# ScalarE drains the token products between two exps in the last step of a pair

### What does this kernel compute?

```python
scores = scale * q @ k.T                       # 4 batches, 8 heads, 576 tokens, 64 columns
scores = where(scores >= max(scores) - tau, scores, -1e9)
attn = exp(scores - max(scores)); attn /= sum(attn) + 1e-9
x = attn @ v                                   # heads side by side: 512 columns
h = relu(x.T @ w_tok1) @ w_tok2                # token layer, hidden width 256
u = x + h.T
y = u + relu(u @ w_ch1) @ w_ch2                # channel layer, hidden width 1536
h = relu(y @ w_in)                             # 1024 columns
out = (h * sigmoid(conv3(h))) @ w_out
```

### What does the change do?

`exp_unit` takes a second argument, and the drains of step 4 move into a new function. Where the step has a tile ahead (up to pair 14), they are called behind the first head's exp; otherwise they stand where they stood.

```diff
@@ -612,7 +612,7 @@
             act.wait_ge(tau_used, 2)
             nc.scalar.activation(warm[:, :], ones[:, :], ACT.Exp)
 
-            def exp_unit(unit):
+            def exp_unit(unit, between=None):
 
                 g, k, t = unit
                 i = slot_of(k, t)
@@ -623,6 +623,8 @@
                     act.wait_ge(max_done, tiles_to(g, t) + h + 1)
                     nc.scalar.activation(exps[i][:, h, :], negs[:, i, h, :], ACT.Exp,
                                          bias=neg_max[:, i, h:h + 1], scale=-1.0).then_inc(exp_done, 1)
+                    if h == 0 and between:
+                        drain_token(between)
                 heads = 2 if t < FULL else 1
                 nc.scalar.activation(thresh[:, i, 0:heads], neg_max[:, i, 0:heads], ACT.Identity,
                                      bias=tau_pos[:, 0:1]).then_inc(thr_done, 1)
@@ -731,6 +733,13 @@
             def round_first_u(i):
                 k = slice(i * KM // 2, (i + 1) * KM // 2)
                 nc.scalar.activation(uh[0][:, k, :], uy[:, 0, k, 0:CHUNK], ACT.Copy).then_inc(u_hi_first, 1)
+
+            def drain_token(at):
+                if at.hid:
+                    drain_hidden(at, 1)
+                if at.mix:
+                    drain_u(at.g - 3, 0, 1)
+                    drain_u(at.g - 3, 1, 0)
 
             def body(at):
                 g, k = at.g, at.k
@@ -753,7 +762,7 @@
                         drain_turned_probs(at, s, (1,))
                     ahead = at.unit(s + 2)
                     if ahead:
-                        exp_unit(ahead)
+                        exp_unit(ahead, at if s == 4 else None)
                     if s == 2:
                         if at.mix:
                             drain_u(g - 4, 0, 0)
@@ -773,11 +782,8 @@
                         if PAIRS <= k < PAIRS + 2:
                             unit(0, 3 * (k - PAIRS), 3 * (k - PAIRS) + 1)
                     if s == 4:
-                        if at.hid:
-                            drain_hidden(at, 1)
-                        if at.mix:
-                            drain_u(g - 3, 0, 1)
-                            drain_u(g - 3, 1, 0)
+                        if not ahead:
+                            drain_token(at)
                         if k == PAIRS:
                             unit(0, 1, 2)
```

### What did one profiled run look like?

One profiled execution on the slowest core, in us unless ns is written; L12 is line 12 of the kernel. 1 busy time (PEld: TensorE's weight loads), 2 busy tenths in 40 slices (PEclk: granted clock), 3 DMA queues, 4 the chain that ended last, 5 costly groups with the idle time before them and its releaser, 6 DMA issues.

```text
span 845.5 us, 15190 instructions
## 1 busy us (share of the span) xinstructions
PE 823.7 (97%) x5656; PEld 670.9 (79%) x5656; DVE 417.7 (49%) x829; ACT 413.3 (49%) x914; POOL 257.5 (30%) x202
## 2 busy tenths in 40 slices
PE   8989999999999998899999999999999999999998
PEld 4657777777777767788888888888899999898996
DVE  6887878878878774401211211211214819155380
ACT  5877888878878884211211211211114727265461
POOL 0251223223323224460200200110391726428170
PEclk9999999999999999999999999999999999999999
DMA  9311111111111204000000000000320010100101
GB/s 267 110 47 48 49 48 47 47 47 47 47 47 49 61 2 150 1 1 0 1 1 1 0 1 1 1 0 1 137 63 2 1 51 1 50 13 0 50 0 62
DMA packets 20906, 32.70 MB, mean 39 GB/s; under 512 B 4416, under 2 KB 11136, under 8 KB 20864
## 3 DMA queue, kind: packets, MB, share of 16 engines
q1 hardware_dynamic: 20864, 32.13, 11.8%
HBM read 27.41 MB, written 4.72 MB: 38 GB/s over the span
## 4 chain that ended last, share of the span: by engine, by line
PE 92%; DVE 3%; ACT 2%; issue 2%; DMA 1%; POOL 0%; ACTq 0%; SPq 0%; DVEq 0%; POOLq 0%
PE score L1238 17%; PE score L1353 12%; PE score L1034 7%; PE out_t L1253 4%; PE turn_y L1253 4%; PE mixed L1253 4%; PE turn_x L1253 4%; PE out_t L1129 4%; PE out_t L1338 4%; PE mixed L1129 4%; PE mixed L1181 3%; PE turn_x L1060 3%; PE turn_y L1338 3%; PE mixed L1338 3%; PE turn_x L1338 3%
## 5 line engine op out<-in xcount | busy, mean ns | idle before, releaser
L956 DVE SCALAR_TENSOR_TENSOR h<-score,h 128x512 fp32r<-128x512 f32 (+1 forms) x60 | 38.3, 638 | 243.5 <-ACT h L726 243.5
L726 ACT ACTIVATE h<-score 128x512 fp32r<-128x512 f32 (+1 forms) x60 | 33.3, 555 | 250.5 <-PE score L1238 250.5
L876 DVE TENSOR_SCALAR_CACHE_REDUCE negs<-score,neg_scale 128x576 f32<-128x576 f32 x144 | 112.7, 816 | 60.1 <-PE score L1034 44.8
L893 DVE SCALAR_TENSOR_TENSOR prob<-negs,thresh,exps 128x576 f32<-128x576 f32 x144 | 129.1, 929 | 0.3 <-ACT thresh L627 0.3
L624 ACT ACTIVATE exps<-negs,neg_max 128x576 f32<-128x576 f32 x144 | 104.7, 772 | 1.9 <-DVE negs L876 1.2
L1034 PE MATMUL score<-qk 64*128 64x288 f32 x512 | 85.6, 435 | 2.6 <-DVE negs L876 2.1
L1238 PE MATMUL score<-uh,w1l 128*128 128x512 f32 (+1 forms) x240 | 86.8, 368 | 0.0
L1238 PE MATMUL score<-uh,w1h 128*128 128x512 f32 (+1 forms) x240 | 86.8, 368 | 0.0
L1238 PE MATMUL score<-ul,w1h 128*128 128x512 f32 (+1 forms) x240 | 86.8, 368 | 0.0
L592 POOL TENSOR_TENSOR zl<-z,zh 128x512 fp32r<-128x512 f32 x32 | 54.2, 1693 | 98.7 <-ACT zh_t L814 98.7
L1034 PEld LDWEIGHTS score<-qk 64*128 64x128 f32 x512 | 47.4, 189 | 28.8 <-issue 13.7
(11 more groups left out here) (184 smaller groups left out, 1968.7 us busy)
## 6 DMA issues: line engine op xcount, KB each, us to landing
qk<-in_qk SPq DMA_DIRECT2D x16, 640.0 KB, 3.9
vm<-in_v SPq DMA_DIRECT2D x16, 320.0 KB, 4.2
result<-ostage SPq DMA_DIRECT2D x16, 256.0 KB, 2.1
w1f<-in_moe_w_ch SPq DMA_DIRECT2D x4, 768.0 KB, 10.8
w2f<-in_moe_w_ch SPq DMA_DIRECT2D x4, 768.0 KB, 7.5
wif<-in_moe_w_in SPq DMA_DIRECT2D x1, 2048.0 KB, 7.9
wof<-in_moe_w_out SPq DMA_DIRECT2D x8, 256.0 KB, 2.6
wt2f<-in_moe_w_tok SPq DMA_DIRECT2D x1, 576.0 KB, 9.4
```

The source lines that it names most:

```text
L876: nc.vector.tensor_scalar(negs[:, i, h, :].rearrange("p (c s) -> p c s", c=2), raw_of[h], neg_scale[:, 0:1], None, ALU.mult, ALU.min, accu ...
L893: nc.vector.scalar_tensor_tensor(out=prob[:, i, h * S:(h + 1) * S], in0=negs[:, i, h, :], scalar=thresh[:, i, h:h + 1], in1=exps[i][:, h, ...
L956: nc.vector.scalar_tensor_tensor(out=h3[:, n % RING, 1, 0:w], in0=hidden_banks[n % 4][:, 0:w], scalar=0.0, in1=h3[:, n % RING, 0, 0:w].bit ...
```

### How fast was the old version?

| what | value |
|---|---|
| time, median of 3 runs (lowest, highest) | 847.07 us (847.05, 848.4) |
| the profiled execution's own time | 847.35 us |
| its span in the profile | 845.5 us |
| TensorE matmul, busy | 823.7 us, 97% |
| ScalarE busy, VectorE busy | 413.3 us, 49%; 417.7 us, 49% |
| 60 to 300 us, TensorE busy in each 40 us | 39.3 to 39.5 us |
| one exp of 128x576, mean (L624) | 772 ns |
| one threshold of 128x2, mean from 60 to 300 us (L627) | 286 ns |
| around 205 us: both exps of the next pair's second tile | start 204.03, 1.44 us together |
| its thresholds | start 205.38, 0.28 us |
| step 4's first drain, `h1h` (L683) | start 205.56, 0.36 us |
| VectorE's first mask of that tile | start 207.27, 0.81 us |

### Faster or slower?

Faster: a run takes 0.56% less time than it did.

The changed kernel takes 842.38 us against 847.15 us, medians of six runs each: the ratio is 0.9944, 95% interval 0.9934 to 0.9954, or 4.8 us less. The forecast was 843.8 us.

A forecast was written before the change was run, and what follows sets the result against it. TensorE was taken to bound the pairs by its matmul rows. Gaps of about 4.1 us less 12 x 0.05 of ordinary spacing gave 3.5 us; with 0.2 us given back, 847.15 becomes 843.8 us, range 842.8 to 845.8.

The forecast's parts named there:

- TensorE waits for ScalarE's drain there: At the next pair's start, TensorE's turn of the first tile's tail waits for ScalarE's token-bank drains: about 0.3 us in twelve pairs.
- The whole gap closes, 3.5 us: Before the tail turn: drains come about 0.75 us earlier, 0.6 us before TensorE asks, so twelve gaps close, 3.5 us.
- A stop costs its gap and no more: At the token banks, only the gaps before the tail turn were counted: about 4.1 us, less 12 x 0.05 of ordinary spacing.
- The later second exp and thresholds cost nothing: On ScalarE, both come some 0.65 us later, but VectorE takes up that tile's mask later still, so 0.9 us remain.
- The warning case: VectorE's mask runs late by 0.5 us in twelve pairs; gain gone, about 849.5 us; chance of slower 0.04.
- 0.2 us is given back later in the pair: At waits later in the pair, a little of the gain may be lost again, counted as 0.2 us.

### Why the direction was right and the size too small

The forecast was 3.3 us less, 843.8 us, with 842.8 as the low end; measured were 4.8 us less, 842.38 us. The main cause of the gain is that TensorE, which bounds the kernel, no longer stops at the start of twelve pairs for the token banks, the two PSUM banks that ScalarE has to drain first: the starts of its instructions from the last 64x64 transpose through the tail's transpose to the product with v take 2.58 us in place of 7.24, and the stretch over these pairs fell from 236.47 to 231.83 us.

- **TensorE waits for ScalarE's drain there.** Right. With a copy that held the drain up by 0.53 us, the gap grew by 0.52 us in each of the twelve pairs and the kernel took 853.55 us. With only the hidden or only the mixing product's drains moved, the stretch fell by 2.32 and 2.24 us.
- **The whole gap closes, 3.5 us.** Right: the gaps before the tail's transpose summed to 4.14 us and to 0.65 us after, 3.49 us less. The drain ends 0.71 us before TensorE comes, where the forecast had 0.6.
- **A stop costs its gap and no more.** This is the term that was mis-sized. It was counted from the last transpose before the stop to the first instruction behind it, 0.29 us. The next step, from the tail's transpose to the product with v, took 0.22 to 0.28 us behind a stop and takes 0.15 to 0.18 without one: another 0.1 us a pair, 1.17 us in all. A stop cost 0.39 us. That the 0.1 us belongs to stopping and not to waiting long is shown by two runs: with the drains moved only ahead of the thresholds, which cut the gap to 0.15 us, and with the drains 0.5 us later, which stretched it to 0.86 us, the step was 0.25 and 0.26 us alike. The kernel before had it to read in its pair three, which has no stop and a step of 0.19 us. The Trainium skill, page "TensorE: Matmul & The Clock Gate", section "Step-by-step: what each phase is for", says that one matmul's drain overlaps the next one's fill, so that a stream hides what a single matmul can't. The trace agrees in kind only: the tail's transpose is shown as 0.24 us behind a stop and 0.22 in the stream, and the ends of matmuls are modelled in the profile. What happens inside TensorE in the 0.1 us no run here shows.
- **The later second exp and thresholds cost nothing.** Right. 0.9 us of slack were forecast and 1.07 measured, since the thresholds come 0.54 us later behind the first exp (203.02 - 200.85 = 2.17 us in place of 205.66 - 204.03 = 1.63) and not 0.65; with the second exp another 1.0 us later the kernel still took 842.45 us. The warning case, a late mask and 849.5 us, didn't come.
- **0.2 us is given back later in the pair.** Wrong: nothing was. TensorE's instructions behind the stop kept their distances, and the 540.8 us behind pair 15 were the same.
- **The range.** The mis-sized term (1.2 us) and the 0.2 us held back make 1.4 us, the whole distance of the median from the forecast. Part of the range's width went to the slower side, for which no row spoke.

The matmul busy share hid all of this: it was 97% with twelve stops and 98% without. The Trainium skill, page "Perfetto Trace Analysis", section "Identifying the Most-Contended Engine", says that this share is not a good measure of how near a kernel is to the roofline, because matmuls are pipelined, and has the busy share of the weight loads looked at instead. Here the first gave no sign of the twelve stops, and the second, 79% with them and 80% without, gave none either.

### What carries over to other kernels?

When an engine that bounds the kernel stops, read the starts of its instructions on both sides of the stop, against a pair or step that has none, until they run at the same distance again: here 0.29 us stood in front of the first instruction and 0.10 behind it, and in one pair with a shorter stop all of it stood behind. A drain that frees a bank for the bounding engine goes ahead of work on the draining engine that has slack, and only as far ahead as the wait asks: being ahead of both exps gave nothing over being between them. After each move look for the wait that now ends last; three moves of this kind gave stretches of 4.64, then 2.82, then 0.54 us less, because each time another drain that stands behind ScalarE's exps became the one to be waited for.

### What did the runs show of the hardware?

- A stop of TensorE costs about 0.10 us beyond the wait, whether the gap in front is 0.15, 0.34 or 0.86 us: the step to the next product takes 0.25 to 0.28 us in pairs 4 to 13 and 0.20 to 0.26 in the last two, and 0.15 to 0.18 in all twelve pairs of the changed kernel.
- Where TensorE waits for a bank, its transpose starts 0.14 to 0.15 us after ScalarE's drain ends (206.20 to 206.34 and 204.66 to 204.81 us), in the last two pairs 0.25. So a drain that ends as the last transpose starts still leaves a gap of 0.15 us, and one that ended 0.08 us before it (87.58 and 87.66 us) left no gap but the longer step, 0.27 us. In the changed kernel, with 0.70 us or more between drain and tail turn, neither is left; nothing was tried between.
- TensorE's granted clock fell near 60 us of the span in 10 of the 13 profiles (0.52 and 0.63 in two windows of 4 us in the kernel before, 1.00 in the changed one). Each time TensorE had stood still for 0.51 and 1.32 us with 0.5 us between, and the clock fell within the second pause or up to 1.6 us behind it. The same two pauses stand in the other three profiles, where it stayed up. It cost up to 20.83 - 19.39 = 1.44 us, more than a quarter of what the change is worth.
